# First batch's gated sums and rounding in another order, a store in front of a load, loads of parts in four portions, two outputs' homes and the last products' order

## The diff under test

The part loads are cut into four portions instead of three. The store of the last split of the first batch goes ahead of the load for last group 1. Two outputs of stage `d` = 1 of the first batch are kept where the halves of `B11`'s last pair lay, instead of in raw buffer space. The sums of the second down piece are formed by POOL at the end of the first gated layer instead of inside the second batch's first expert. The last stage of the products of both batches takes product 7 ahead of the second half of product 5. DVE, ACT and POOL form and round the first gated layer's pair sums in another order, and some products and portions change places.

```diff
-LOADS = (A11, A12), (A22, S3), (S1, S2, S4)
+LOADS = (A11, A12), (S1, S2), (A22, S3), (S4,)
-LAST_ORDER = (1, 2, 6, 5, 7, 4, 3)
+FIRST_SUMS = ((0, T1), (0, T2), (0, T4), (1, T1), (0, T3), (1, T2), (1, T4), (2, T1), (1, T3), (2, T2), (2, T4), (3, T1),
+              (2, T3), (3, T2), (3, T3), (3, T4))
+FIRST_LOWS = (0, T3), (0, T4), (1, T3), (1, T4), (2, T4), (2, T3), (3, T3), (3, T4)
...
+        self.later_end = [nc.alloc_sbuf_tensor_at(f"later_end{m}", [P, TT], F32,
+                                                  offset=places[(OPS * m + B11) * KH + KH - 1]) for m in range(2)]
...   x_load
-        sp.wait_ge(self.t_low, 2 * (KH - 1) - 1)
+        for p, b in ((0, T2), (1, T4)):
+            self.wait_pair_low(sp, 0, p, b)
...   load_split
-            sp.wait_ge(self.dn_product, self.dn_count(DOWNS * stage + j // 2, (2, 4, 3)[p]))
+            sp.wait_ge(self.dn_product, self.dn_count(DOWNS * stage + j // 2, (2, 5, 4, 3)[p]))
...   end_of
-        return self.gates[m] if d and m < 2 else self.spare[4 + m]
+        if d:
+            return self.gates[m] if m < 2 else self.later_end[m - 2]
+        return self.spare[4 + m]
...   stores
-        for p, done in enumerate(((11, 22), (21,), (12,))):
+        for p, c in enumerate(ENDS):
             for r in places:
                 self.load_split(sp, r, p)
-            for c in done:
-                self.store_end(sp, t, d, c)
+            self.store_end(sp, t, d, c)
...   sync
         self.load_last(sp, 0, 0)
+        self.store_split(sp, self.ring(UPS - 1))
         self.load_last(sp, 0, 1)
-        self.store_split(sp, self.ring(UPS - 1))
         self.x_load(sp)
...   down_s1_s3 (second piece)
-            for s in range(2):
-                eng.wait_ge(self.y_stored[s], 16 * (DOWNS * len(ENDS) // 2))
...   down_groups, stage d = 1 of both batches
             self.down_group(pe, j, 5, (0, 1))
-            self.down_group(pe, j, 2)
+            self.down_group(pe, j, 2, (0, 1))
             self.down_group(pe, j, 6, (2, 3))
+            self.down_group(pe, j, 2, (2, 3))
+            self.down_group(pe, j, 7)
             self.down_group(pe, j, 5, (2, 3))
-            for p in (7, 4, 3):
-                self.down_group(pe, j, p)
+            self.down_group(pe, j, 4)
+            self.down_group(pe, j, 3)
...   gated, t == 0: products 5 and 6 of the third group change places
...   second gated layer's portions: (B21, 1) ahead of (T4, 0) on ACT and POOL
...   second_expert_gpsimd
-        if e == 0:
-            self.down_sums(pool, 1)
...   first_gated_gpsimd
-        for p in range(KH):
-            self.pair_lows(pool, 0, p, T3)
-            if p == KH - 2:
-                self.gated_h11_low(pool, 0, p + 1)
-            self.pair_lows(pool, 0, p, T4)
+        for p, b in FIRST_LOWS:
+            if (p, b) == (KH - 2, T4):
+                self.gated_h11_low(pool, 0, KH - 1)
+            self.pair_lows(pool, 0, p, b)
         ...
         self.down_sums(pool, 0)
+        self.down_sums(pool, 1)
...   gated_vector's groups, t == 0: u2 of the third group first, T3 of a pair after the next T1,
...   T1's low part later
```

More of the change, by code:

```diff
@@ L1014, in load_piece @@
             self.wait_split(sp, uses[-2])
+        if m == self.FIRST:
+            self.wait_pair_low(sp, 0, KH - 2, T3)
         if m == self.FIRST + 1:
@@ L1114, in end_of @@
             return self.end[len(ENDS) * d + m]
-        return self.gates[m] if d and m < 2 else self.spare[4 + m]
+        if d:
+            return self.gates[m] if m < 2 else self.later_end[m - 2]
+        return self.spare[4 + m]
     def wait_end(self, eng, t, d, c):
         if t == 0 and d and ENDS.index(c) < 2:
-            eng.wait_ge(self.t_low, 2 * (KH - 1))
+            self.wait_pair_low(eng, 0, KH - 2, T4)
             eng.wait_ge(self.h_low[11], self.pair_h(0, KH - 2))
-        elif t == 0 and d:
-            for s in range(2):
-                eng.wait_ge(self.y_stored[s], 16 * (len(ENDS) // 2))
     def load_splits(self, sp, *groups):
@@ L1265, in up_high @@
     def up_high(self, act, r):
[L1266 to L1270, removed]
         self.up_raw_high(act, r)
@@ L1280, in up_raw_high @@
         nc, s = self.nc, self.slot_at(r)
+        if r >= 3:
+            before, i = self.user(r - 3)
+            if before == "up":
+                act.wait_ge(self.p3, i + 1)
+            act.wait_ge(self.split_stored[s], 32 * (r // 3))
         act.wait_ge(self.a_step, 4 * r + 2)
@@ L1640, in dn_count @@
     def dn_count(j, p):
-        order = LAST_ORDER if j in (1, DOWNS * (E + 1) + 1) else DOWN_ORDER
-        return len(order) * j + order.index(p) + 1
+        return len(DOWN_ORDER) * j + DOWN_ORDER.index(p) + 1
     @staticmethod
@@ L1669, in pair_count @@
     def pair_count(self, t, p, b):
+        if t == 0:
+            return FIRST_SUMS.index((p, b)) + 1
         return 4 * (KH * (E + 1) * t + p) + self.pair_sums(p).index(b) + 1
@@ L1677, in wait_pair_low @@
         elif b < T3:
-            eng.wait_ge(self.t4_low, 2 * p + b - T1 + 1)
+            order = (T1, T2) if p < KH - 1 else (T2, T1)
+            eng.wait_ge(self.t4_low, 2 * p + order.index(b) + 1)
         else:
-            eng.wait_ge(self.t_low, 2 * p + b - T3 + 1)
+            eng.wait_ge(self.t_low, FIRST_LOWS.index((p, b)) + 1)
     @staticmethod
@@ L1857, in gated @@
         self.product7(pe, i0 + 1)
-        self.product5(pe, i0 + 2)
+        if t == 0:
+            self.product6(pe, i0 + 2)
+        else:
+            self.product5(pe, i0 + 2)
         self.product4(pe, i0 + 1)
         self.product3(pe, i0 + 1)
-        self.product6(pe, i0 + 2)
+        if t == 0:
+            self.product5(pe, i0 + 2)
+        else:
+            self.product6(pe, i0 + 2)
         self.product2(pe, i0 + 2)
@@ L1995, in pair_raw @@
                 return self.gates[0 if b == B11 else 1][:, :]
-            block = {T1: 4, T2: 5, B11: 6 + p, T3: (0, 1, 4)[p], T4: 2 + p}[b]
+            if p == KH - 2:
+                return self.spare[0][:, :]
+            block = {T1: 4, T2: 5, B11: 6 + p, T3: p, T4: 2 + p}[b]
             return self.x[:, block * TT:(block + 1) * TT]
@@ L2040, in gated_scalar @@
         if t:
-            for b, k in ((B11, 0), (B21, 0), (B22, 0), (T1, 0), (T2, 0), (T3, 0), (B11, 1), (B22, 1), (T4, 0), (B21, 1)):
+            for b, k in ((B11, 0), (B21, 0), (B22, 0), (T1, 0), (T2, 0), (T3, 0), (B11, 1), (B22, 1), (B21, 1), (T4, 0)):
                 self.portion_high(act, b, k)
@@ L2060, in gated_scalar @@
                 self.pair_high(act, t, p, T1)
+            elif t == 0 and q % 2:
+                self.pair_high(act, t, p - 1, T3)
             self.gated_kept(act, t, q)
-            if t == 0 and q < KF - 3:
-                self.up_high(act, self.ring(i0 + q + 3))
+            r = self.ring(i0 + q + 3) if t == 0 and q < KF - 3 else None
             if q % 2 == 0:
+                if r is not None:
+                    self.up_raw_high(act, r)
                 if p:
-                    self.pair_high(act, t, p - 1, T3)
+                    if t:
+                        self.pair_high(act, t, p - 1, T3)
                     self.pair_high(act, t, p, T1)
+                if r is not None:
+                    self.up_sums_high(act, r)
             elif q < KF - 1:
                 self.gated_h22(act, t, p)
+                if r is not None:
+                    self.up_raw_high(act, r)
                 self.pair_high(act, t, p, T2)
+                if r is not None:
+                    self.up_sums_high(act, r)
                 self.pair_high(act, t, p, T4)
@@ L2238, in first_gated_gpsimd @@
         self.down_sums(pool, 0)
+        self.down_sums(pool, 1)
     def second_gated_gpsimd(self, pool):
-        for b, k in ((B11, 0), (B21, 0), (T1, 0), (T2, 0), (B22, 0), (T3, 0), (B11, 1), (B22, 1), (T4, 0), (B21, 1)):
+        for b, k in ((B11, 0), (B21, 0), (T1, 0), (T2, 0), (B22, 0), (T3, 0), (B11, 1), (B22, 1), (B21, 1), (T4, 0)):
             self.portion_low(pool, self.nc.gpsimd, b, k)
@@ L2276, in add_u2 @@
         elif i:
-            dve.wait_ge(self.c12_made, i)
+            dve.wait_ge(self.c12_made, i - 1 if i == KH * E + 2 else i)
         self.after_down(dve, i, "c12")
@@ L2586, in gated_sums @@
         self.gated_product(dve, t, f)
-        if 0 < f < KF - 1:
+        if 0 < f < KF - 1 and (t or f > 1):
             self.add_u2(dve, i + 1)
@@ L2610, in pair_sum @@
         if p:
-            if t or b < T3:
+            if t or p > 1 and b < T3:
                 self.wait_pair_low(dve, t, p - 1, b)
@@ L2615, in pair_sum @@
             if b <= T2:
-                dve.wait_ge(self.t_made, self.pair_count(t, p - 1, T3))
+                dve.wait_ge(self.t_made, self.pair_count(t, p - 1, T2 if t == 0 and b == T1 else T3))
+            if t == 0 and p == KH - 2 and b == T3:
+                dve.wait_ge(self.a_raw_low, RING0)
         else:
@@ L2641, in rest @@
                 self.pair_h_low(dve, t, p - 1, 22)
+                if t:
```

(12 more changed lines are left out.)

## The computation

```python
def _moe_ref(x, domain_probs, w1, w2):
    p = domain_probs / (domain_probs.sum(-1, keepdims=True) + 1e-09)
    out = 0
    for e in range(4):
        out += p[:, e:e + 1] * (np.maximum(x @ w1[e], 0.0) @ w2[e])
    return out

def _moe2_ref(x, w1, w2, w3, w_out):
    a = x @ w1
    b = x @ w2
    h = a * b @ w3
    return (h @ w_out)

def reference(q, k, v, ...):            # batch 2, 8 heads, 768 positions, head size 64
    attn_out = softmax(local and global window scores + bias) @ v
    x = attn_out as 1536 tokens x 512 channels
    x = _moe_ref(x, ...)                # 4 experts, 512 -> 1024 -> 512
    return _moe2_ref(x, ...)            # "gated": 512 -> 1024 twice, product, then w3 @ w_out
```

## The kernel as it stood

| | |
|---|---|
| time, median of 3 runs | 800.34 us (798.87 to 801.72) |
| profiled execution, own time | 803.45 us |
| its span in the profile | 801.4 us |
| PE busy | 785.4 us (98%), 4726 matmuls |
| DVE, ACT, POOL busy | 491.1, 341.0, 550.8 us |
| granted TensorE clock | 0.999 of full speed |
| DMA | 175.13 MB, mean 219 GB/s, 61406 packets |

### One profiled run, no edit

One profiled execution on the slowest core, in us unless ns is written; L12 is line 12 of the kernel. 1 busy time (PEld: TensorE's weight loads), 2 busy tenths in 40 slices (PEclk: granted clock), 3 DMA queues, 4 the chain that ended last, 5 costly groups with the idle time before them and its releaser, 6 DMA issues.

```text
span 801.4 us, 14261 instructions
## 1 busy us (share of the span) xinstructions
PE 785.4 (98%) x4726; PEld 747.5 (93%) x4726; DVE 491.1 (61%) x1061; ACT 341.0 (43%) x733; POOL 550.8 (69%) x515
## 2 busy tenths in 40 slices
PE   9999999999999999999999999999999999999997
PEld 7677779999999999999988899899999999999997
DVE  6896687513624533634878548448568568777741
ACT  5476785424522531533443317317317327333320
POOL 3489898698893894797797618947947938943330
PEclk9999999999999999999999999999999999999999
DMA  7943565867684585575367993383482482448773
GB/s 242 405 159 114 192 228 209 343 263 282 225 327 165 197 317 199 200 267 206 131 267 254 375 349 129 119 259 116 121 279 94 131 280 83 132 171 298 254 244 116
DMA packets 61406, 175.13 MB, mean 219 GB/s; under 512 B 7040, under 2 KB 14224, under 8 KB 61328
## 3 DMA queue, kind: packets, MB, share of 16 engines
q1 hardware_dynamic: 58816, 168.74, 58.9%
q10 hardware_dynamic: 2448, 5.38, 2.0%
q0 software_dynamic: 64, 0.03, 0.1%
HBM read 115.89 MB, written 58.22 MB: 217 GB/s over the span
## 4 chain that ended last, share of the span: by engine, by line
PE 74%; POOL 12%; DMA 6%; DVE 2%; SPq 2%; issue 2%; ACT 1%; DVEq 0%; POOLq 0%; ACTq 0%
PE bank L50 23%; PE bank L52 22%; PE bank L51 22%; POOL al L1380 3%; PE bank L627 3%; DMA al<-splits 3%; PE bank L637 3%; PE bank L656 3%; POOL sl L2177 2%; POOL bl L1466 1%; DMA x<-x_second 1%; POOL al L1302 1%; POOL al L1292 1%; DMA fold_wo_raw<-m_out 1%; DMA fold_mt_raw<-m3t 1%
## 5 line engine op out<-in xcount | busy, mean ns | idle before, releaser
L50 PE MATMUL bank<-bh,ah 128*128 128x384 f32 x672 | 226.2, 337 | 3.2 <-DVE parts L2279 1.4
L52 PE MATMUL bank<-bh,al 128*128 128x384 f32 x672 | 224.7, 334 | 0.0
L51 PE MATMUL bank<-bl,ah 128*128 128x384 f32 x672 | 224.6, 334 | 0.0
L50 PEld LDWEIGHTS bank<-bh,ah 128*128 128x128 f32 x672 | 126.1, 188 | 7.2 <-issue 3.9
L51 PEld LDWEIGHTS bank<-bl,ah 128*128 128x128 f32 x672 | 126.2, 188 | 0.0
L52 PEld LDWEIGHTS bank<-bh,al 128*128 128x128 f32 x672 | 126.2, 188 | 0.0
L50 PE MATMUL bank<-sh,ah 128*128 128x384 f32 x336 | 113.1, 337 | 5.6 <-DMA al<-splits 1.7
L52 PE MATMUL bank<-sh,al 128*128 128x384 f32 x336 | 112.4, 334 | 0.0
L51 PE MATMUL bank<-sl,ah 128*128 128x384 f32 x336 | 112.3, 334 | 0.0
L50 PE MATMUL bank<-hh,w2h 128*128 128x384 f32 x256 | 85.5, 334 | 0.0
L51 PE MATMUL bank<-hl,w2h 128*128 128x384 f32 x256 | 85.5, 334 | 0.0
(11 more groups left out here) (192 smaller groups left out, 1573.9 us busy)
## 6 DMA issues: line engine op xcount, KB each, us to landing
raw<-weights SPq DMA_DIRECT2D x56, 512.0 KB, 3.6
splits<-ah SPq DMA_DIRECT2D x28, 896.0 KB, 4.1
splits<-al SPq DMA_DIRECT2D x28, 896.0 KB, 6.4
ah<-splits SPq DMA_DIRECT2D x64, 256.0 KB, 3.4
al<-splits SPq DMA_DIRECT2D x64, 256.0 KB, 4.2
ah<-splits SPq DMA_DIRECT2D x32, 384.0 KB, 4.9
al<-splits SPq DMA_DIRECT2D x32, 384.0 KB, 6.1
k<-k SPq DMA_DIRECT2D x8, 704.0 KB, 6.9
```

Of the source, the lines that this page charges most:

```text
L50: nc.tensor.matmul(out, wh, xh, start=start, stop=False, skip_group_check=adds_on)
L51: nc.tensor.matmul(out, wh, xl, start=False, stop=False, skip_group_check=adds_on)
L52: return nc.tensor.matmul(out, wl, xh, start=False, stop=stop, skip_group_check=adds_on)
```

## Timing with the edit

Faster: a run takes 1.4% less time than it did.

The changed kernel takes 789.3 us (median of 4 runs, 788.76 to 790.2) against 799.92 us before (798.87 to 801.72, 4 runs): a ratio of 0.9861, 95% interval 0.9837 to 0.9886.

What follows compares the result with a forecast made beforehand. The prediction took PE to bound the kernel, with only its waits able to shrink. Terms of 2.0 (POOL), 1.3 (u3) and 1.4 us (loads) made 4.7, less 1 for new waits: 3.7 us gained, 796.6 us, range 794.0 to 799.8.

Steps and rivals of the forecast that it cites:

- The bound: Whole kernel: PE, busy 785.4 of 801.4 us, bounds it; no matmul is taken away, so only its waits can shrink.
- POOL's term: Second down piece's sums on POOL: moved into an idle hole of 14.91 us, they end 2.0 us of PE waits.
- The last products' term: Last products: product 7, with half of product 5 behind it, ends both waits for the sum u3, 1.3 us.
- The loads' term: Split weight parts that DMA brings late, 2.8 us in four waits: half is counted as gained, 1.4 us.
- The step that failed: Where the change acts, PE's short waits end last on late split weight parts, POOL's low parts and the sum u3.
- The deduction of 1 us for new waits: 1 us taken off: PE meets its next producer sooner, and the new DVE and ACT order may hold some gated-layer product.
- The way to the other side: First gated layer's pair sums late, about 0.6 us per group, early store delaying loads: 5 us new waits, 800.6 us, not faster.

## Looking back

### Why the prediction was wrong: the right way, a third of the size

**The cause of the 10.6 us** (799.92 to 789.3 us) is that PE lost nearly all its waits between 395 us of the span and the end: by the distances between the starts of its matmuls (each distance above 0.174 us, the one without a wait, counted as lost) it lost 13.7 us there before and 1.9 us after, in two traces whose spans are 13.5 us apart. The matmuls are the same 4726. The waits are separate and nearly add up. A kernel that had only the loads' side of the change (four portions in their new order, the store ahead of the load, the outputs' new homes, and the second gated layer's portions) took 796.72 us against 800.35 us before on the same chip, 3.6 us gained; the rest of the change, the order of the first gated layer, POOL's moved sums and the last products' order, gives the other 7.4 us. The two add up to 11.0 us beside the 10.6; the kernels were timed on different chips.

**The bound, right.** The forecast said that PE, busy 785.4 of 801.4 us, bounds the kernel, and that only its waits can shrink. So it was, but waits also stand inside the busy time: with the same 4726 matmuls it fell to 781.6 us, as a matmul next to a wait overlaps less.

**POOL's term, right.** It held that the second down piece's sums, 3.1 us of POOL, would move into a hole and end 2.0 us of waits. With them put back alone the kernel took 791.19 us, 1.9 us more, and both waits, 1.6 and 0.3 us, returned.

**The last products' term, right in mechanism, its size uncertain.** It held that product 7 with half of product 5 behind it would end two waits for the sum u3, 1.3 us. With the old order alone the two waits of 0.65 us came back, but the time rose by only 0.8 us, to 790.13 us; the starts say 1.9 us for the two waits. Over all waits that trace lost 1.1 us more than the changed kernel's, since a wait of 0.7 us that comes and goes between executions was missing; so the 0.8 us is likely too small.

**The loads' term, too small.** It counted half of the 2.8 us printed for late parts, 1.4 us. 3.6 us were gained by the loads' side alone. Three things were missed. A wait costs more than its printed idle time, since the matmuls on its two sides do not overlap: 1.14 us for a printed 0.87, so the four waits hold 3.8 us and not 2.8. All four went, and not half; one new wait for a part, 0.7 us by the starts, stood in the changed kernel's trace. And a wait of 0.52 us at 454 us whose releaser is printed as "issue", together with a smaller one behind it 1.1 us by the starts, went with them and was in no term. What it waited for is not known. With three portions alone put back the median was 793.42 us, 4.1 us more, with one part 1.96 us late; the size is loose, since the four runs lie at 791 and at 795 us. The reason given first, that the store's bytes leave the full stretch, was worth little: with the store alone put back behind the load the kernel took 790.03 us, 0.7 us more, and its ratio to the kernel before was the same 0.9861.

**The step that failed** is the one that named the waits: "the waits are short and end last on three things". A fourth was in the same list of waits, 1.4 us in three waits for the sum u2 in the first gated layer, and by the runs the largest term after the loads' side. The forecast put the reordering of that layer only on the other side, as a risk ("the other order on DVE and ACT may hold some product"). With the layer's order undone alone the kernel took 792.04 us, 2.7 us more, and the three waits for u2 were back at 1.4 us; the starts lost 3.1 us in that layer against 0.5. Two of the three waits can be followed in the trace of before: DVE stood 1.68 us in front of a low part whose high ACT had not rounded, since ACT first rounded a weight group that POOL had not finished, and the sum u2 that PE needed stood behind it in DVE's order.

**The deduction of 1 us for new waits** was about right: two are printed behind 395 us after the change, 0.2 us for the sum u3 of the gated layer in its new order and 0.4 us for a part, together 1.2 us by the starts. In the sum: 4.7 counted and 1 taken off, against 10.6.

**The way to the other side**, several groups of the gated layer late by 0.6 us each, is what the kernel before already had (two waits of 0.6 us and one of 0.2) and the change removed.

### What to carry to other kernels

Before costing a change, set every row of the list of waits of the bounding engine beside a hunk of the diff; a row left without a hunk, and a hunk left without a row, are the terms that are missing. Cost a wait by the distance between the starts around it, less the distance without a wait, and not by the idle time printed beside it; here that was 0.25 to 0.3 us more for each wait, and a loss of 0.3 us was printed as no wait at all. Where an engine runs in order, look in front of a late sum for an instruction that waits for a third engine: here the new order, in which the sum no longer stands behind such an instruction, gave back 2.7 us, with one new wait of 0.5 us (by the starts) already in that.

### What the runs showed of the hardware

- With 128x384 operands the distance between matmul starts is 0.174 us at the full clock, while one is shown 0.33 us long. The Trainium skill ("TensorE: Matmul & The Clock Gate", "Back-to-back issue gap") gives N/2.4 + 2.5 ns for the isolated gap of a matmul over N columns, an estimate of 162.5 ns for N = 384; the trace has 0.174 us in a row of matmuls with a weight load for each, and the measurement decides.
- One wait of 1.96 us for a late part, with PE busy 0.21 of 2.00 us, was followed by starts 0.32 us apart at a mean granted clock of 0.57 from 457 to 461 us, the lower level (1.2 instead of 2.4 GHz) for most of it. A wait of 1.59 us in the kernel before was not followed by such a fall: the granted clock stayed at 1.00 from 507 to 512 us. So a late part can cost more than its own wait, here about 1.5 us more (an estimate from ten distances of 0.32 instead of 0.174 us). What decided it is not shown. This was in the kernel with three portions put back, whose runs lie at 791 and 795 us; the mean clock of the long ones (0.997, 0.999) does not set them apart from the short ones (0.998, 1.0).
- Cutting the loads finer, with `S1, S2` ahead of `A22, S3`, helped though the DMA share was 1.0 in the stretch: with three portions in the old order put back alone the kernel took 793.42 us instead of 789.3. 175.13 MB went in 70621 instead of 61406 packets, and `S1`, `S2` no longer stood in one portion with `S4`. The runs do not part the cut from the order. The Trainium skill ("Perfetto Trace Analysis", "DMA Optimizations") says that splitting DMAs into smaller chunks may let some start sooner, for DMA engines that are generally idle; here they were full (1.03 from 440 to 450 us), and the cut and the new order together paid all the same.
